# Token mixing over two batches: four block sums replaced by seven block products (Strassen)

## What was changed

The four blocks of y are written as a 2 x 2 by 2 x 2 block product: token half by (r, i) times (r, i) by batch. Seven products in the form of Strassen and Winograd stand for eight, each of 6 x 4 x 3 = 72 matmuls. Sums of products are partly made by letting a product run on in the PSUM banks of the one before it (`fresh` False), and partly by adding a bank to x's place. Four of the seven weight parts are sums or differences of quarters of the weights; GpSimd forms them and splits all seven beside the late MLP, and they are stored to device memory (`tok_parts`), from which each product loads its own. The z operands for the second batch are also combined (`apart`, `turned`, `across`, `back`) by VectorE and GpSimd.

```diff
+            def load_tok(s):
+                if s >= 2:
+                    sp.wait_ge(plain_ready, s - 1)
+                sp.dma_start(tok_sb[:, s % 2, :, :], wtokT[:, s * P:(s + 1) * P, :].rearrange(
+                    "r p n -> p r n")).then_inc(tok_loaded[s % 2], 16)
+            def store_tok(s):
+                sp.wait_ge(plain_ready, s + 1)
+                sp.dma_start(tok_parts[s, :, 0:PLAIN, :, :], tok_plain[:, :, :, :].bitcast(F32)).then_inc(plain_stored, 16)
+                if s + 2 < TILES:
+                    load_tok(s + 2)
+                sp.wait_ge(mixed_ready, s + 1)
+                sp.dma_start(tok_parts[s, :, PLAIN:PARTS, :, :], tok_mixed[:, :, :, :].bitcast(F32)).then_inc(mixed_stored, 16)
...
+            def stage_tok(s):
+                pool.wait_ge(tok_loaded[s % 2], 16 * (s // 2 + 1))
+                if s >= 1:
+                    pool.wait_ge(mixed_ready, s)
+                w = tok_sb[:, s % 2, :, :]
+                first, last = w[:, :, 0:CN], w[:, 1, CN:SEQ]
+                a11, a12, a21, a22 = w[:, 0, 0:CN], w[:, 1, 0:CN], w[:, 0, CN:SEQ], w[:, 1, CN:SEQ]
+                nc.gpsimd.tensor_tensor(tok_sum[:, 2, :], a11, a21, ALU.subtract)
+                step(nc.gpsimd.tensor_tensor(tok_sum[:, 0, :], a21, a22, ALU.add))
+                step(nc.gpsimd.tensor_tensor(tok_sum[:, 1, :], tok_sum[:, 0, :], a11, ALU.subtract))
+                step(nc.gpsimd.tensor_tensor(tok_sum[:, 3, :], a12, tok_sum[:, 1, :], ALU.subtract))
+                if s >= 1:
+                    pool.wait_ge(plain_stored, 16 * s)
+                high(tok_plain[:, 0:2, 0, :], first)
+                step(high(tok_plain[:, 2, 0, :], last))
+                low(tok_plain[:, 0:2, 1, :], first, tok_plain[:, 0:2, 0, :])
+                low(tok_plain[:, 2, 1, :], last, tok_plain[:, 2, 0, :]).then_inc(plain_ready, 1)
+                if s >= 1:
+                    pool.wait_ge(mixed_stored, 16 * s)
+                step(high(tok_mixed[:, :, 0, :], tok_sum[:, :, :]))
+                low(tok_mixed[:, :, 1, :], tok_sum[:, :, :], tok_mixed[:, :, 0, :]).then_inc(mixed_ready, 1)
...
+            split_quarter(EARLY_QUARTERS)
+            stage_tok(0)
+            stage_tok(1)
+            split_quarter(LAST)
+            stage_tok(2)
+            stage_tok(3)
+            pool.wait_ge(ch_mm, CT * CHUNKS * LATE)
+            pool.wait_ge(theta_loaded, 16)
+            step(high(wth[:, :, :], raw_theta))
+            low(wtl[:, :, :], raw_theta, wth[:, :, :]).then_inc(theta_split, 1)
+            stage_tok(4)
+            stage_tok(5)
...
+        Product = namedtuple("Product", "part bank fresh block ends")
+        PRODUCTS = [Product(1, 0, True, (0, 0), None), Product(0, 0, True, (0, 0), 0),
+                    Product(3, 1, True, (1, 1), None), Product(4, 0, False, (1, 0), None),
+                    Product(6, 1, False, (1, 0), 1), Product(5, 0, False, (1, 1), 2),
+                    Product(2, 0, False, (0, 1), 3)]
+        P2, P1, P5, P6, P3, P7, P4 = range(PARTS)
...
         def mixing_pool(pool):
             def rotate(t):
                 pool.wait_ge(trig_ready, t + 1)
                 for r in range(2):
                     tr = trig[:, t % 2, r, :].rearrange("p (q d) -> p q d", q=PAIRS)
-                    last = nc.gpsimd.tensor_tensor(tr, x_tile(t // TILES, t % TILES), tr, ALU.mult)
+                    to = tr if t < TILES else z_next[:, t - TILES, r, :].rearrange("p (q d) -> p q d", q=PAIRS)
+                    last = nc.gpsimd.tensor_tensor(to, x_tile(t // TILES, t % TILES), tr, ALU.mult)
                 last.then_inc(z_ready, 1)
+            def turn_by(s):
+                pool.wait_ge(apart_ready, s + 1)
+                nc.gpsimd.tensor_tensor(turned[:, s, :], z_next[:, s, 1, :], apart[:, s % 2, :],
+                                        ALU.subtract).then_inc(turned_ready, 1)
...
         def rotation_scalar(act, t):
...
-            if 2 <= t < TT + 2:
+            if 2 <= t < TILES + 2:
                 m = t - 2
                 act.wait_ge(z_ready, m + 1)
-                nc.scalar.activation(z_hi[m // TILES][:, m % TILES, :, :], trig[:, m % 2, :, :],
-                                     ACT.Copy).then_inc(z_high, 1)
+                nc.scalar.activation(z_hi[:, m, :, :], trig[:, m % 2, :, :], ACT.Copy).then_inc(z_high, 1)
+            if t - 3 >= TILES:
+                s = t - 3 - TILES
+                act.wait_ge(apart_ready, s + 1)
+                nc.scalar.activation(apart_h[:, s, :], apart[:, s % 2, :], ACT.Copy).then_inc(apart_high, 1)
...
         def rotation_vector(dve, t):
             if 1 <= t < TT + 1:
                 m = t - 1
                 s = m % 2
+                if m == 0:
+                    dve.wait_ge(plain_stored, 16 * TILES)
+                    dve.wait_ge(mixed_stored, 16 * TILES)
...
-            if t >= 3:
+            if 3 <= t < TILES + 3:
                 m = t - 3
                 dve.wait_ge(z_high, m + 1)
...
+            if t - 3 >= TILES:
+                s = t - 3 - TILES
+                dve.wait_ge(apart_high, s + 1)
+                nc.vector.tensor_tensor(apart_l[:, s, :], apart[:, s % 2, :], apart_h[:, s, :].bitcast(F32),
+                                        ALU.subtract).then_inc(apart_split, 1)
+            if TILES <= t - 2 < TT:
+                s = t - 2 - TILES
+                dve.wait_ge(z_ready, t - 1)
+                if s >= 2:
+                    dve.wait_ge(turned_ready, s - 1)
+                nc.vector.tensor_tensor(apart[:, s % 2, :], z_next[:, s, 0, :], z_hi[:, s, 0, :].bitcast(F32),
+                                        ALU.subtract).then_inc(apart_step, 1)
+                dve.wait_ge(apart_step, s + 1)
+                nc.vector.tensor_tensor(apart[:, s % 2, :], apart[:, s % 2, :], z_lo[:, s, 0, :].bitcast(F32),
+                                        ALU.subtract).then_inc(apart_ready, 1)
...
         def mixing_vector(dve):
...
+            def add(j, between=None):
...
+                for d in range(DC):
+                    dve.wait_ge(y_mm, j * DC + d + 1)
+                    bank = mix_bank[PRODUCTS[j].bank][d]
+                    for i, n, home in home_pieces(block, d):
+                        to = home if end is None else columns(u_end[end % 2][:, d, :], i, n)
+                        last = nc.vector.tensor_tensor(to, columns(bank, i, n), home, ALU.add)
+                    last.then_inc(u_added, 1)
...
             for t in range(TILES + 1, TT + 3):
                 rotation_vector(dve, t)
+                if t == TT:
+                    add(P2)
+            add(P1)
...
         def mixing_tensor(pe):
...
+            def product(j):
+
+                high, low, split = operand[j]
+                fresh = PRODUCTS[j].fresh
                 for s in range(TILES):
+                    k = j * TILES + s
+                    if j == P2:
                         rotation_tensor(pe, TILES + 1 + s)
+                    pe.wait_ge(part_loaded[k % RING], 16 * (k // RING + 1))
+                    pe.wait_ge(split, s + 1)
...
+            def bank_free(j, d):
...
+                elif j == P5:
+                    pe.wait_ge(frac_ready, TT)
+                    pe.wait_ge(x2T_kept, TT)
+                else:
+                    read_by = {P1: P2, P6: P1, P3: P5, P7: P6, P4: P7}[j]
+                    pe.wait_ge(u_added, read_by * DC + d + 1)
...
+            for j in (P2, P1, P5, P6, P3):
+                product(j)
+            channels(0)
+            product(P7)
+            channels(1)
+            product(P4)
+            channels(2)
+            channels(3)
```

More of the change, by code:

```diff
@@ L54 @@
 HALVES = TILES // CT
+PARTS = 7
+PLAIN = 3
 MASKED = 8e9
@@ L757, in wait_for_bank @@
                 pe.wait_ge(turn_out, free_at[n])
-        def mlp_sync(sp):
+        tok_sb = placed("tok_sb", 124, [P, 2, 2, SEQ])
+        tok_sum = placed("tok_sum", 136, [P, PARTS - PLAIN, CN])
+        tok_plain = placed("tok_plain", 142, [P, PLAIN, 2, CN], F32R)
+        tok_mixed = placed("tok_mixed", 151, [P, PARTS - PLAIN, 2, CN], F32R)
+        tok_loaded = [sem(f"tok_loaded{s}") for s in range(2)]
+        tok_step, plain_ready, mixed_ready = sem("tok_step"), sem("plain_ready"), sem("mixed_ready")
+        plain_stored, mixed_stored = sem("plain_stored"), sem("mixed_stored")
+        def mlp_sync(sp):
+            def load_tok(s):
[10 more added lines that the diff above has]
+                sp.dma_start(tok_parts[s, :, PLAIN:PARTS, :, :], tok_mixed[:, :, :, :].bitcast(F32)).then_inc(mixed_stored, 16)
+            sp.wait_ge(turn_mm, turn["xT", EARLY - 1, DC - 1] + 1)
+            load_tok(0)
+            load_tok(1)
             for j in range(6, 2 * QUARTERS):
                 load_raw(sp, j)
+            store_tok(0)
+            store_tok(1)
+            sp.wait_ge(w_split, (2 * QUARTERS - 1) * DC)
+            sp.dma_start(raw_theta, w_theta.rearrange("(c p) n -> p c n", p=P)).then_inc(theta_loaded, 16)
```

(174 more changed lines are left out.)

166 lines of the change are left out of this document (72 added, 94 removed).

## What the kernel has to compute

```python
theta = x @ w_theta
zr, zi = x * np.cos(theta), x * np.sin(theta)
yr = np.einsum('ts,bsd->btd', w_tok_r, zr)
yi = np.einsum('ts,bsd->btd', w_tok_i, zi)
u = x + (yr + yi)
return u + np.maximum(u @ w_ch, 0.0)
```

## Baseline

| | us |
|---|---|
| median of 3 runs (lowest, highest) | 540.22 (539.85, 540.65) |
| span of the profiled execution | 539.2 |
| TensorE (PE) busy | 529.1, 98% |
| VectorE (DVE) busy | 265.4, 49% |
| ScalarE (ACT) busy | 168.5, 31% |
| GpSimd (POOL) busy | 182.7, 34% |
| mean DMA rate | 69 GB/s |

### One profiled run, no edit

The page is one execution under the profiler, slowest core; times in us unless marked ns, Lnnn a source line. Parts: engine busy times, 40 slices in busy tenths (PEclk is TensorE's granted clock), DMA queues, the critical chain, the costliest instruction groups (busy, mean ns, idle before and its releaser), DMA issues.

```text
span 539.2 us, 8658 instructions
## 1 busy us (share of the span) xinstructions
PE 529.1 (98%) x3364; PEld 482.3 (89%) x3364; DVE 265.4 (49%) x672; ACT 168.5 (31%) x428; POOL 182.7 (34%) x161
## 2 busy tenths in 40 slices
PE   7989999999999999999999999999999999999997
PEld 6778898899888998999988999797899999999997
DVE  7655945557556553223222132275865668316054
ACT  4464544345443521111101111445555422000010
POOL 5494300000000000795000600033599798362500
PEclk9989999999999999999999999999999999999999
DMA  6844244032320000135000200000032123332202
GB/s 203 255 144 148 65 154 153 16 91 71 90 67 0 21 1 1 26 132 157 0 1 0 61 28 1 0 1 1 1 87 60 40 78 89 121 114 79 68 28 90
DMA packets 24809, 36.94 MB, mean 69 GB/s; under 512 B 2240, under 2 KB 17600, under 8 KB 24768
## 3 DMA queue, kind: packets, MB, share of 16 engines
q1 hardware_dynamic: 24768, 36.38, 21.8%
HBM read 33.23 MB, written 3.15 MB: 67 GB/s over the span
## 4 chain that ended last, share of the span: by engine, by line
PE 81%; POOL 10%; DVE 4%; issue 3%; ACT 1%; DMA 0%; POOLq 0%; DVEq 0%; ACTq 0%
PE bank L1540 12%; PE bank L1156 12%; PE bank L918 12%; PE bank L938 12%; PE bank L1174 11%; PE bank L1558 6%; POOL trig L1301 4%; PE bank L568 4%; PE bank L548 3%; PE bank L531 3%; POOL ring_l L1284 3%; PE bank L1392 3%; POOL ring_h L1281 2%; PE bank L502 1%; PE bank L850 1%
## 5 line engine op out<-in xcount | busy, mean ns | idle before, releaser
L918 PE MATMUL bank<-xnT,w1h 128*128 128x256 f32 x384 | 73.8, 291 | 1.8 <-DVE xnT L873 1.8
L1156 PE MATMUL bank<-xnT,w1h 128*128 128x384 f32 x256 | 65.2, 335 | 0.0
L1540 PE MATMUL bank<-ring_h,z_hi 128*128 128x384 f32 x192 | 64.9, 338 | 0.1
L918 PEld LDWEIGHTS bank<-xnT,w1h 128*128 128x128 f32 x384 | 60.3, 192 | 4.7 <-DVE xnT L873 2.0
L1540 PE MATMUL bank<-ring_h,z_lo 128*128 128x384 f32 x192 | 64.3, 335 | 0.0
L1540 PE MATMUL bank<-ring_l,z_hi 128*128 128x384 f32 x192 | 64.2, 334 | 0.0
L1301 POOL TENSOR_TENSOR trig<-x,trig 128x512 f32<-128x512 f32 x24 | 32.8, 1389 | 67.9 <-ACT trig L1348 67.9
L918 PE MATMUL bank<-xnT,w1l 128*128 128x256 f32 x192 | 54.4, 284 | 0.0
L842 POOL TENSOR_TENSOR rstd<-rtmp,minus_half 128x2 f32<-128x2 f32 x6 | 4.2, 697 | 143.2 <-DVE rtmp L813 143.2
L484 ACT ACTIVATE sp_buf<-sp_buf,row_max 128x256 f32<-128x256 f32 (+1 forms) x96 | 46.0, 481 | 19.6 <-DVE row_max L428 19.6
L1284 POOL TENSOR_TENSOR ring_l<-raw,ring_h 128x768 fp32r<-128x768 f32 x24 | 47.7, 1990 | 2.0
(11 more groups left out here) (128 smaller groups left out, 1111.0 us busy)
## 6 DMA issues: line engine op xcount, KB each, us to landing
raw<-wtokT SPq DMA_DIRECT2D x24, 384.0 KB, 3.3
raw<-w SPq DMA_DIRECT2D x8, 1024.0 KB, 6.5
v_sb<-vwin SPq DMA_DIRECT2D x16, 256.0 KB, 3.0
k_sb<-kcols SPq DMA_DIRECT2D x16, 200.0 KB, 3.6
q_sb<-qT SPq DMA_DIRECT2D x24, 128.0 KB, 3.1
outT<-out_sb SPq DMA_DIRECT2D x16, 192.0 KB, 1.9
v_sb<-vwin SPq DMA_DIRECT2D x8, 192.0 KB, 3.3
k_sb<-kcols SPq DMA_DIRECT2D x8, 136.0 KB, 3.5
```

The lines of the kernel that those rows point to most:

```text
L918: last = nc.tensor.matmul(bank_of(n)[:, 0:AN], wt[q][:, d, f * P:(f + 1) * P], xnT[:, AT * c:AT * c + AT, low, d, :], start=(d, m) == orde ...
L1156: last = nc.tensor.matmul(h_bank[f % 2][:, 0:CN], wt[slot][:, d, fs], tokens(low, d), start=first, stop=(d == DC - 1 and wt is w1l))
L1540: last = nc.tensor.matmul(bank, zt[b][:, s, r, ds], wt[j % RING][:, r, :], start=(s == 0 and r == 0 and m == 0), stop=(s == TILES - 1 and ...
```

## A guess before measuring

The prediction took TensorE's matmuls to bound the changed stage, with a VectorE and ScalarE loop stalling it in P2. It summed 540.2 - 12.5 + 18 to about 546 us, range 538 to 552.

## Timing with the edit

The kernel now needs 2.4% more time.

The changed kernel takes 553.3 us (median of 4 runs, 552.51 to 554.17) against 540.06 us before: the ratio is 1.0243, 95% interval 1.0228 to 1.0257. It is 13.2 us slower. Slower was forecast, but with 546 us and a range that ends at 552 us, so the size was missed.

What follows compares the result with a forecast made beforehand.

Steps and rivals of the forecast that it cites:

- The gain of 12.5 us: TensorE's mixing products: seven products of 72 matmuls replace four passes of 144, so 72 matmuls go, 12.5 us less.
- The loop: In P2, VectorE and ScalarE wait on each other: about 8.9 us a turn for three turns, 16 to 19 us lost.
- frac of tile 6: VectorE's operation in P2 from which the forecast counted P1's start: at about 45 us instead of 27.
- apart_l and two apart operations of about 0.9 each, half the 1.78 us of z_lo: VectorE's last operations in a P2 turn, each priced at half the measured time of z_lo.
- ScalarE's five operations: In a P2 turn: kept copy 0.60 us, Abs and two Sin 0.6 to 0.7 each, copy apart_h about 0.6.
- Behind P1 every operand should be ready in time: For the products after P1: no further waiting for operands, so no time added to the sum.
- The staging of the weights beside the late MLP: GpSimd's staging, some 77 us, fits beside the late MLP, ending a few us before the first rotation needs it.
- 13 us of GpSimd per token tile: Forecast GpSimd time to stage one token tile's weights, from 4.61 us per 2048 elements.
- -12.5 + 18 = +5.5 us: Whole kernel: 12.5 us of matmuls removed, 18 us of stall around P2 added, on 540.2 us.
- The way to the other side: In P2, VectorE and ScalarE slip apart: 6 us a turn, stall about 6 us, time 534 us; faster had 0.19.

Runs made afterwards that it cites:

- the orders repaired: Changed kernel with apart_l a turn later, P2's addition first, back only behind P6, and VectorE's list behind P1 in order of need: 535.24 us, ratio 0.9903.

## Review

### Why the prediction was right in direction and wrong in size

- **The main cause.** The first product, P2, alternates with the rotations of the second batch, one token tile a turn; the next product, P1, uses the same PSUM banks and waits until VectorE has added P2. The change removes 12.5 us of matmuls and makes P2 wait for a loop over two other engines. VectorE's `apart_l` waits for a ScalarE copy (`apart_h`) that ScalarE's list puts behind this turn's kept copy and Sin, which in turn wait for VectorE's frac and x2Tl of the same turn. A turn took 9.6 us, where TensorE has 5.3 us of work. With only that order changed (`apart_l` one turn later) the kernel went from 553.3 to 541.45 us, and with the copy ahead of the Sin instead, to 540.24 us. The loop cost 12 to 13 us, as much as the whole net loss of 13.2 us.
- **The gain of 12.5 us (72 matmuls at 0.173 us): right.** With the orders repaired TensorE is busy 516.2 us against 529.1 before, 12.9 us less.
- **The loop: right in mechanism, 2.6 us short.** The forecast had three turns of 8.9 us and P1 45 us after "frac of tile 6"; the turns were 9.4, 9.6 and 9.6 us, and P1 started 47.6 us after the end of that frac (49.8 us after its start; the forecast does not say which it counts from). The step that failed is "apart_l and two apart operations of about 0.9 each, half the 1.78 us of z_lo": `apart_l` took 1.36 us and the first apart operation 1.77 us, both beside GpSimd's products, and only the second 0.69. The 1.78 us had been measured beside GpSimd too; with GpSimd idle the same z_lo takes 1.22 us and a first apart operation 0.68 (at 395.20 us of the changed kernel). So half of it is neither the one duration nor the other. ScalarE's five operations gave a little back, 2.8 us instead of the 3.15 in the forecast.
- **The clock: left out of the sum, 2.5 us.** Idle time in P2 brought the granted clock down to 0.83 and 0.55, and 63 matmuls of P1 took 13.95 us; with unused matmuls in the gaps the clock stayed at 1.00 and they took 11.42 us. In TensorE's busy time the low clock shows as about 6.0 us (522.2 against 516.2 with the orders repaired); the part in P2 is hidden behind VectorE's turns.
- **"Behind P1 every operand should be ready in time": wrong, 2.1 us.** TensorE waited 1.3 us ahead of P3 (the fifth product) for the addition of P5, and 0.8 us at `channels(0)` for that of P3; what came late were these additions. Behind P1 VectorE worked through 27.8 us of additions and low parts before P3 could start, while TensorE had 26.5 us of matmuls. It was that long because GpSimd prepared the operands of the last product (`back`) beside it: `zi_l` took 1.78 us each there and 0.68 us once `back` came later, at the same DMA rate. VectorE then came to the addition of P5 after 14.2 us instead of 26.9. That move alone still made the kernel 560.26 us, since VectorE's list held the addition of P3 behind operations that waited for `back`. Only together with a new order of VectorE's list did it pay.
- **The staging of the weights beside the late MLP: free, as forecast.** With five sixths of it left out the time was 553.96 us. The forecast's 13 us of GpSimd per token tile holds as well: five tiles less were 65.1 us less.
- **The sum.** The forecast was -12.5 + 18 = +5.5 us. With what was measured, 2.6 more in the loop, 2.5 of clock, 0.5 of P1's first matmuls paced by the addition (11.42 against 10.9), 1.3 ahead of P3 and 0.8 at `channels(0)`, it comes to 13.2; measured were 13.1 to 13.2. Three small terms beside it cancel: 0.6 us of slower first matmuls behind those last two waits, 0.4 us more behind the last matmul, and a first theta that started 1.1 us earlier (340.82 against 341.93 us). In ten variants of the changed kernel it started between 340.85 and 341.72, so that most of this can be spread between executions; that was not tested on the kernel before.
- **The way to the other side, 534 us with a turn of 6 us: half right.** With turns of 6.55 us and nothing else changed it was 541.45, since P1 still waited 4.0 us for the addition of P2 and its 63 matmuls still took 13.90 us. The other 6 us needed that addition first, `back` later and VectorE's list behind P1 put in order: then 535.24 us. With x2Tl earlier in P2 as well it was 534.94 us, and 533.3 us with the loop cut on ScalarE; between these two the clock made the difference.

### What to carry to other kernels

When a change puts new operations between engines, draw one turn of the pipeline as a closed path, through each engine's list in order and not only through the data. An operation that waits for a copy of the same turn behind unrelated work makes a loop of the sum of all; taken one turn later, or with the copy taken first, it gave back 12 to 13 us here. Price an operation as it runs beside the other engines' work, not as half of one that was measured beside it. A cut in the busiest engine's work leaves every other list less time, so price those lists too, and when work is moved on one engine move its readers in the others' lists too.

### What the runs showed of the hardware

- VectorE and GpSimd slow each other. A 128x512 `tensor_tensor` of VectorE with both inputs in SBUF took 0.68 us with GpSimd idle and 1.34 to 1.78 us beside its work. x2Tl, which has one input in PSUM, took 0.68 us in both kernels' P2, with GpSimd at work or not. GpSimd's own `back` operations took 1.3 us with no such operation of VectorE beside them, 1.6 us beside one, and 1.73 and 1.89 us beside an unbroken row of them. The Trainium skill, "SBUF — State Buffer", section "Who interferes with whom", says that a VectorE `tensor_tensor` contends with GpSimd's reads when both its inputs are in SBUF, and that the pair of ports that the two share is an exclusive lock. This case's times agree: `apart_l` began at 403.01 us, while a product of GpSimd ran until 403.82, and ended at 404.36; GpSimd's next product, begun at 403.8, took 1.74 us instead of 1.28 and ended at 405.52; `apart`, begun at 404.29, ended at 406.07. Each ends 0.54 us (VectorE) or 1.16 us (GpSimd) after the other's end, a little under the 0.68 and 1.28 us that it takes alone.
- TensorE's granted clock, 1.00 at 400 to 410 us although TensorE was busy only 5.7 of these 10 us, was 0.83 in the next two stretches of 10 us and 0.55 in the one with the 9.0 us wait: a mix of its two levels, 2.4 and 1.2 GHz. The single matmuls show both levels: in P1 they follow each other every 0.32 us until 441 us and every 0.173 us behind it. In the version with all orders repaired the waits before P1 were 1.5 us and less, and the stretches from 380 to 500 us all show 1.00. The same wait of 2.1 us ahead of P1 was followed by 0.85 in one profile and by 1.00 in another.
